# Attention operands moved earlier and in another order, and the expert weights split in the drain by ScalarE and VectorE

**Trace summary.** The page is one execution under the profiler, slowest core; times in us unless marked ns, Lnnn a source line. Parts: engine busy times, 40 slices in busy tenths (PEclk is TensorE's granted clock), DMA queues, the critical chain, the costliest instruction groups (busy, mean ns, idle before and its releaser), DMA issues. The chain is left out here.

```text
span 602.8 us, 9693 instructions
## 1 busy us (share of the span) xinstructions
PE 549.0 (91%) x3280; PEld 434.4 (72%) x3280; DVE 392.6 (65%) x776; ACT 325.7 (54%) x700; POOL 88.2 (15%) x92
## 2 busy tenths in 40 slices
PE   1769999999999999888989999986888989999997
PEld 0657777767776767487877878665766968978986
DVE  1587777777777786234444455647977995794472
ACT  2558788877888778334575645615652440440420
POOL 2060000000000020300141001012165430310000
PEclk9979999999999999989999999997999989999999
DMA  4573454454545451043222222001340000000001
GB/s 116 151 217 90 95 153 117 122 129 103 143 112 154 111 139 49 0 107 70 53 54 53 54 54 52 1 1 38 104 138 19 35 1 35 18 2 35 18 0 52
DMA packets 25618, 45.17 MB, mean 75 GB/s; under 512 B 4080, under 2 KB 11760, under 8 KB 25456
## 3 DMA queue, kind: packets, MB, share of 16 engines
q1 hardware_dynamic: 25584, 44.73, 28.2%
HBM read 17.97 MB, written 4.72 MB: 38 GB/s over the span
## 5 line engine op out<-in xcount | busy, mean ns | idle before, releaser
L628 DVE TENSOR_REDUCE smin<-score 128x1 f32<-128x768 f32 x96 | 91.9, 957 | 45.8 <-PE score L487 41.6
L562 ACT ACTIVATE prob<-score,sbias,ssc 128x768 f32<-128x768 f32 x96 | 95.4, 993 | 24.5 <-DVE sbias L631 21.5
L486 PE MATMUL score<-khh,qhl 128*128 128x384 f32 x192 | 76.1, 397 | 13.0 <-DMA qhl<-lo 8.1
L576 ACT COPY probT<-turned 128x384 f32<-128x384 f32 x144 | 63.9, 478 | 36.2 <-PE turned L499 36.2
L499 PE MATMUL turned<-ident,prob 128*128 128x128 f32 x576 | 80.9, 277 | 2.8 <-DVE probT L646 2.1
L499 PEld LDWEIGHTS turned<-ident,prob 128*128 128x128 f32 x576 | 70.1, 143 | 8.1 <-DVE probT L646 2.8
L519 PE MATMUL mixed<-probT,v_nat 128*64 128x384 f32 x360 | 67.8, 499 | 0.0
L487 PE MATMUL score<-klm,qm 128*128 128x384 f32 x192 | 66.8, 348 | 0.0
L486 PEld LDWEIGHTS score<-khh,qhl 128*128 128x128 f32 x192 | 37.5, 195 | 40.2 <-issue 33.3
L1395 PE MATMUL score<-m_h,wk_h 128*128 128x384 f32 x128 | 45.1, 353 | 8.0 <-DVE m_l L1513 4.2
L1395 PE MATMUL score<-m_l,wk_h 128*128 128x384 f32 x128 | 44.0, 343 | 0.0
(11 more groups left out here) (153 smaller groups left out, 1168.6 us busy)
## 6 DMA issues: line engine op xcount, KB each, us to landing
khh<-qhl SPq DMA_DIRECT2D x32, 192.0 KB, 3.2
qk<-in_qT_dram SPq DMA_DIRECT2D x16, 192.0 KB, 3.4
qk<-in_kT_dram SPq DMA_DIRECT2D x16, 192.0 KB, 3.4
qm<-qhl SPq DMA_DIRECT2D x16, 192.0 KB, 3.5
klm<-lo SPq DMA_DIRECT2D x16, 192.0 KB, 4.0
qhl<-lo SPq DMA_DIRECT2D x16, 192.0 KB
v_nat<-in_v_dram SPq DMA_DIRECT2D x8, 384.0 KB, 3.2
out_dram<-res SPq DMA_DIRECT2D x12, 256.0 KB, 2.0
```

What stands on the lines that cost most here:

```text
L486: pe.matmul(o, qhl[h][:, w], khh[h][:, cols(n)], start=True, stop=False)
L562: act.activation(prob[s % 2][:, :, :], score[s % 2][:, :, 0:HALF], ACT.Exp, bias=sbias[:, s % 2, :], scale=ssc[:, s % 2, :], accum_out=ssu ...
L576: act.copy(*turned_copy(p, s, half)).then_inc(probT_act, 1)
L628: dve.tensor_reduce(smin[:, b, :], score[b][:, :, 0:HALF], AX.XY, ALU.min).then_inc(min_ready, 1)
```

**Old kernel.**

- time, median of 3 runs: 604.67 us (604.61 to 606.41)
- profiled execution, its own time: 604.62 us
- its span in the profile: 602.8 us
- TensorE busy: 549.0 us (91%)
- VectorE, ScalarE, GpSimd busy: 392.6, 325.7, 88.2 us
- TensorE busy in 16 to 47 us / in 47 to 202 us: 22.15 of 31.00 / 155.00 of 155.00 us
- high part, 128x768, ScalarE (L550) / low part, VectorE (L595): 0.93 / 1.01 us
- first hash matmuls of the heads at slot 6 of step 0 / slot 0 of step 1: start at 29.72 / 47.31 us

**Reference program.**

```python
def _attn_ref(q, k, v, proj):            # B=2, H=8, S=768, D=64, 6 hash bits
    q_bucket = ...                       # from the signs of q @ proj
    k_bucket = ...
    mask = q_bucket[:, :, :, None] == k_bucket[:, :, None, :]
    scores = np.where(mask, scale * np.matmul(q, k.transpose(0, 1, 3, 2)), -1000000000.0)
    scores = scores - np.max(scores, axis=-1, keepdims=True)
    attn = np.exp(scores)
    attn = attn / (np.sum(attn, axis=-1, keepdims=True) + 1e-09)
    return np.matmul(attn, v)
# _moe_ref: gate over E=4 experts; each expert is a causal attention with
#   q = x @ wq[e], k = x @ wk[e], v = x @ wv[e], and (a @ v) @ wo[e], top 2 of 4 summed
# _moe2_ref: token shift with mu_k, mu_r; relu(xk @ w_k)**2 @ w_v, times sigmoid(xr @ w_r)
```

**Change tried.** At the start, the first query and key loads go out from two queues (SyncE's and ScalarE's), and ScalarE's queue issues the three moves of the first head's high parts as soon as they are there. In all later heads SyncE issues these three moves before it waits for the bits and the low part, and the move that overwrites the lower half of `qhl` waits for the two `khh` moves alone and goes before the bit rows. There are two `lo` tiles, one for each head of a pair, and in slot 0 of step 0 VectorE makes the low part ahead of the row minimum. GpSimd's splits of the expert weights are gone. All weights are loaded behind the moves of the last pair, into separate room, and split in slots 2 to 5 of the drain, the high parts by ScalarE and the low parts by VectorE.

```diff
--- before.py
+++ after.py
@@ -150,7 +150,7 @@
             khh = [sb(f"khh{n}", [P, S], F32R) for n in range(2)]
             qm = [sb(f"qm{n}", [P, S], F32R) for n in range(2)]
             klm = [sb(f"klm{n}", [P, S], F32R) for n in range(2)]
-            lo = sb("lo", [P, S], F32R)
+            lo = [sb(f"lo{n}", [P, S], F32R) for n in range(2)]
             bits = sb("bits", [P, QW], F32R)
             scale_qk = sb("scale_qk", [P, 1], F32)
             prob = [sb(f"prob{n}", [P, 2, HALF], F32) for n in range(2)]
@@ -167,7 +167,8 @@
             ssum = [sb(f"ssum{h}", [P, NT], F32) for h in range(2)]
             rden = [sb(f"rden{h}", [P, NT], F32) for h in range(2)]
             rinv = [sb(f"rinv{h}", [P, NT], F32) for h in range(2)]
-            w_raw = sb("w_raw", [P, DC * E * P], F32)
+            QK, VGW = DC * E * P, DC * VG
+            w_raw = sb("w_raw", [P, QK + VGW], F32)
 
             hash_loaded = sem("hash_loaded")
             hash_zeroed = sem("hash_zeroed")
@@ -273,8 +273,9 @@
             n_qk = [per_step(lambda p, h=h: (["q", "k"] if p == -1 or (scores_in(p) and p < PAIRS - 1) else []), by=16)
                     for h in range(2)]
             n_v = [Count({p: [0] for p in range(n, PAIRS, 2)}, by=16, passes=LOOPS) for n in range(2)]
-            n_moved = [per_step(lambda p, h=h: ["kk0", "kk1", "qq", "kl"] if prepares_in(p, 1 - h) else [], by=16)
+            n_moved = [per_step(lambda p, h=h: ["qq", "kl"] if prepares_in(p, 1 - h) else [], by=16)
                        for h in range(2)]
+            n_kk = [per_step(lambda p, h=h: ["kk0", "kk1"] if prepares_in(p, 1 - h) else [], by=16) for h in range(2)]
             n_bits = [per_step(lambda p, h=h: ["q", "k", "ql"] if prepares_in(p, 1 - h) else [], by=16)
                       for h in range(2)]
 
@@ -311,6 +312,17 @@
             q_d = qT.rearrange("b h d s -> (b h) d s")
             k_d = kT.rearrange("b h d s -> (b h) d s")
 
+            def weight_parts():
+                flat = [t[:, :, :, :].rearrange("p c e n -> p (c e) n") for t in (wqk_h, wqk_l)]
+                raw = w_raw[:, 0:QK].rearrange("p (c n) -> p c n", n=P)
+                q, k = slice(0, D), slice(D, P)
+                return [(flat[0][:, :, q], flat[1][:, :, q], raw[:, :, q], (w_loaded[0], 16), True),
+                        (flat[0][:, :, k], flat[1][:, :, k], raw[:, :, k], (w_loaded[0], 16), False),
+                        (wvg_h[:, :, :], wvg_l[:, :, :], w_raw[:, QK:QK + VGW].rearrange("p (c n) -> p c n", n=VG), (w_loaded[1], 16), False),
+                        *[(wo_h[:, c, :], wo_l[:, c, :], mlp_raw[c][:, :], (w_loaded[2], 16 * EC), False) for c in range(EC)]]
+
+            W_AT = {2: [0], 3: [1], 4: [2], 5: [3, 4]}
+
             def cols(half):
                 return slice(half * HALF, (half + 1) * HALF)
 
@@ -342,23 +354,24 @@
 
                     n = 1 - h
                     up, low, bit = slice(0, D), slice(D, P), slice(0, 2 * NB)
-                    qhl_, khh_, qm_, klm_ = [t[n][:, :].bitcast(F32) for t in (qhl, khh, qm, klm)]
-                    lo_, bits_ = lo[:, :].bitcast(F32), bits[:, :].bitcast(F32)
+                    qhl_, khh_, qm_, klm_, lo_ = [t[n][:, :].bitcast(F32) for t in (qhl, khh, qm, klm, lo)]
+                    if p >= 0:
+                        sp.wait_ge(hi_done, n_split(p, h, i))
+                        sp.dma_start(khh_[up], qhl_[low]).then_inc(k_moved[n], 16)
+                        sp.dma_start(khh_[low], qhl_[low]).then_inc(k_moved[n], 16)
+                        sp.dma_start(qm_[low], qhl_[up]).then_inc(operands_moved[n], 16)
                     sp.wait_ge(bits_done, n_bit(p, h, i))
-                    sp.dma_start(bit_rows[n], bits_).then_inc(bits_out, 16)
+                    sp.dma_start(bit_rows[n], bits[:, :].bitcast(F32)).then_inc(bits_out, 16)
                     sp.wait_ge(lo_done, n_split(p, h, i))
-                    sp.dma_start(khh_[up], qhl_[low]).then_inc(operands_moved[n], 16)
-                    sp.dma_start(khh_[low], qhl_[low]).then_inc(operands_moved[n], 16)
-                    sp.dma_start(qm_[low], qhl_[up]).then_inc(operands_moved[n], 16)
                     sp.dma_start(klm_[low], lo_[low]).then_inc(operands_moved[n], 16)
+                    sp.wait_ge(k_moved[n], n_kk[n](p, "kk1", i))
+                    sp.dma_start(qhl_[low], lo_[up]).then_inc(bits_moved[n], 16)
                     sp.wait_ge(bits_out, n_out(p, h, i))
                     apart = bit_rows[n].rearrange("(c r) n -> r c n", r=QD)
                     sp.dma_start(qm_[bit].rearrange("r (c n) -> r c n", c=NQ), apart[bit]).then_inc(bits_moved[n], 16)
                     sp.dma_start(klm_[bit].rearrange("r (c n) -> r c n", c=NQ), apart[2 * NB:4 * NB]).then_inc(bits_moved[n], 16)
-                    sp.wait_ge(operands_moved[n], n_moved[n](p, "kl", i))
-                    sp.dma_start(qhl_[low], lo_[up]).then_inc(bits_moved[n], 16)
-
-                load_qk(0, 0)
+
+                sp.dma_start(qk[0][0:D, :], q_d[0]).then_inc(qk_loaded[0], 16)
                 sp.wait_ge(hash_zeroed, 1)
                 sp.dma_start(hash_f[0:D, 0:NB], proj).then_inc(hash_loaded, 16)
                 sp.dma_start(hash_f[D:P, 3 * NB:4 * NB], proj).then_inc(hash_loaded, 16)
@@ -369,9 +382,6 @@
 
                 def step(p, i):
 
-                    if p == PAIRS - 1:
-                        sp.wait_ge(w_split, 1)
-                        sp.dma_start(w_raw[:, 0:DC * VG], w_vg.rearrange("p c n -> p (c n)")).then_inc(w_loaded, 16)
                     for h in range(2):
                         if scores_in(p) and p < PAIRS - 1:
 
@@ -381,16 +391,17 @@
                         if prepares_in(p, h):
                             move(p, h, i)
                         if (p, h) == (0, 0):
-                            sp.dma_start(w_raw[:, :], w_qk.rearrange("p c e n -> p (c e n)")).then_inc(w_loaded, 16)
                             load_v(1, 1)
+                    if p == PAIRS - 1:
+                        sp.dma_start(w_raw[:, 0:QK], w_qk.rearrange("p c e n -> p (c e n)")).then_inc(w_loaded[0], 16)
+                        sp.dma_start(w_raw[:, QK:QK + VGW], w_vg.rearrange("p c n -> p (c n)")).then_inc(w_loaded[1], 16)
+                        for c in range(EC):
+                            sp.dma_start(mlp_raw[c][:, :], wo.rearrange("e d n -> (e d) n")[c * P:(c + 1) * P, :]).then_inc(w_loaded[2], 16)
                     if 1 <= p < PAIRS - 1:
                         sp.wait_ge(mixed_done, n_R(p, 1, i))
                         load_v(i * 2 + (p + 1), (p + 1) % 2)
 
                 run_steps(sp, step)
-                sp.wait_ge(w_split, 2)
-                sp.dma_start(w_raw[:, 0:EC * DM].rearrange("p (c n) -> p c n", c=EC),
-                             wo.rearrange("e d n -> (e d) n").rearrange("(c p) n -> p c n", p=P)).then_inc(w_loaded, 16)
 
             @block.gpsimd
             def _(pool):
@@ -413,40 +424,17 @@
                     pool.tensor_tensor(rinv_w[:, :, h, :], ones[:, :].unsqueeze(1).broadcast_to([P, NT, D]),
                                        rinv[h][:, :].unsqueeze(2).broadcast_to([P, NT, D]), ALU.mult).then_inc(wide_ready, 1)
 
-                lots = ((wqk_h[:, :, :, :].rearrange("p c e n -> p (c e n)"), wqk_l[:, :, :, :].rearrange("p c e n -> p (c e n)")),
-                        (wvg_h[:, :, :].rearrange("p c n -> p (c n)"), wvg_l[:, :, :].rearrange("p c n -> p (c n)")),
-                        (wo_h[:, :, :].rearrange("p c n -> p (c n)"), wo_l[:, :, :].rearrange("p c n -> p (c n)")))
-
-                def split_weights(n):
-
-                    hi_, lo_ = lots[n]
-                    x = w_raw[:, 0:hi_.shape[1]]
-                    pool.wait_ge(w_loaded, 16 * (n + 1))
-                    if n == 0:
-                        xq = x.rearrange("p (c n) -> p c n", n=P)[:, :, 0:D]
-                        pool.tensor_tensor(xq, xq, minus_scale[:, :].unsqueeze(2).broadcast_to([P, DC * E, D]),
-                                           ALU.mult).then_inc(w_scaled, 1)
-                        pool.wait_ge(w_scaled, 1)
-                    pool.tensor_copy(hi_, x).then_inc(w_hi, 1)
-                    pool.wait_ge(w_hi, n + 1)
-                    pool.tensor_tensor(lo_, x, hi_.bitcast(F32), ALU.subtract).then_inc(w_split, 1)
-
                 def step(p, i):
                     if mixes_in(p):
 
                         pool.wait_ge(side_filled, n_side(p - 1, ("bit", 1) if p < PAIRS else ("R", 1), i))
                         spread(p, 1, i)
-                    if p == 0:
-                        split_weights(0)
-                    if p == PAIRS - 1:
-                        split_weights(1)
                     if scores_in(p):
                         if p >= 1:
                             pool.wait_ge(side_filled, n_side(p, ("R", 1), i))
                         spread(p, 0, i)
 
                 run_steps(pool, step)
-                split_weights(2)
 
             @block.tensor
```

(53 more changed lines are left out.)

**Forecast.** TensorE was taken as busy throughout attention steps 1 to 7, ScalarE as pacing step 0, so gains lie at the edges. Start 3.6 + low part 0.7 + step 0 5.5 + step 7 0.9 - drain 0.5 = 10.2 us: 594.5 us, range 592 to 598.

**Outcome.** The edit saved 1.7% of the run time.

| | before | changed |
|---|---|---|
| time, median | 605.54 us (604.61 to 609.04, 4 runs) | 596.17 us (595.39 to 597.65, 4 runs) |
| profiled execution, its own time / span | 604.62 / 602.8 us | 597.65 / 595.9 us |
| TensorE, VectorE, ScalarE, GpSimd busy | 549.0, 392.6, 325.7, 88.2 us | 548.3, 390.0, 329.9, 72.8 us |

The ratio is 0.9832, with a 95% interval of 0.9802 to 0.9863: faster by 1.7%, or about 10.2 us of 605.5. The medians are 9.4 us apart.

What follows compares the result with a forecast made beforehand.

Steps and rivals of the forecast that it cites:

- step 0: Attention's first step: without GpSimd's weight splits, which hold up VectorE's bias and idle ScalarE, 5.5 us come off.
- start: Before the first score: with high-part moves issued early from ScalarE's queue, the bit moves land last, about 3.6 us sooner.
- low part: At the start: the low part leaves VectorE's queue between the first two row minima, 0.7 us more gained.
- step 7: Attention step 7: the same GpSimd collision stretches VectorE's bias to 1.52 us; 0.9 us comes back.
- drain: Drain: high parts need about 5.0 us against ScalarE's 3.97 us idle, low parts end before the last store; 0.5 us charged.
- The steady steps: Attention steps 1 to 7: TensorE is busy throughout, so reordered moves are worth nothing there.

**Why the prediction came out right.**

The prediction was 594.5 us, from a gain of 10.2 us; measured were 596.17 us and a ratio that makes 10.2 us. **The main cause is that GpSimd no longer holds VectorE in step 0**: six slots (the query tiles of one head) of the attention's first step fell from 17.59 to 11.58 us, 6.0 of the 10.3 us that the trace shows up to the end of the first layer. The second cause is the earlier first score, 3.8 us. That the sum came out to a tenth is partly luck: up to the end of the first layer the terms were off by +0.5 (step 0), +0.2 (start), -0.7 (low part), -0.3 (step 7) and +0.5 us (drain), which cancel, and behind it the profiled execution lost 3.4 us that nobody forecast. By the medians the gain is 9.4 us.

**Step 0, 5.5 us forecast, 6.0 measured.** The argument was that VectorE's one-column instruction of 3.63 us stood beside a GpSimd operation of 4.52 us and starved ScalarE. The ends coincide: 38.48 + 3.63 = 42.11 us and 37.58 + 4.52 = 42.10 us. So do those of the three other stretched instructions that steps 0 and 7 of the kernel before show. Step 0 has two, which end at 35.57 us (beside a GpSimd operation that ends at 35.54 us) and at 37.50 us (with the one shown, at 37.50 us), and the bias of 1.52 us in step 7 ends at 224.47 us, GpSimd's operation beside it at 224.46 us:

```profile
33.71 1.86 DVE L610 TENSOR_SCALAR rden<-ssum 128x6 f32<-128x6 f32 x1
...
35.61 1.89 POOL L430 CAST wqk_h<-w_raw 128x2048 fp32r<-128x2048 f32 x1
...
36.73 0.77 DVE L631 SCALAR_TENSOR_TENSOR sbias<-smin 128x1 f32<-128x1 f32 x1
```

The runs part the causes. With the weight part of the change alone the six slots took 11.58 us; with the moves alone 18.65 us; with the 1 MB load back in step 0 but no GpSimd work 11.58 us; and with GpSimd's operations cut into 16 pieces each 12.16 us, although GpSimd was busy 15.4 instead of 8.9 us. So VectorE is held by the single GpSimd instruction under way, and it is the length of that instruction which costs. The Trainium skill, "SBUF — State Buffer", section "SBUF: two separate sides", says so: the port pair that VectorE and GpSimd share is "an exclusive lock, not a bandwidth split", held for the whole instruction by the one that starts first; on VectorE's side it counts instructions in a two-port mode, and those with two inputs from SBUF against a GpSimd operation that reads SBUF. With that rule the trace agrees: the bias has two inputs from SBUF, GpSimd's operations read the weights there, and the short instructions that were held end within 0.03 us of GpSimd's. The same section says that compute and DMA traffic do not slow each other in SBUF; the run with the load in step 0 agrees, with 11.58 us in both.

A small part of the 6.0 us may be TensorE's clock. While VectorE was held TensorE stood still for 3.32 and 1.84 us, and from 38.7 to 44.7 us its granted clock was near 0.50, the 1.2 GHz level; over the six slots it was 0.81 before and 1.00 in the changed kernel. Two microseconds of it, before (stretch, busy us, granted clock, DMA share, GB/s as above):

```profile
42.50:44.70 2.20, 2.07 (x7) 1.86 (x8) 1.16 (x4) 2.20 (x5) 0.38 (x1) 0.50 0.59 183
```

ScalarE was idle for 7.0 of the 17.59 us, 6.3 us of it in the two waits for the bias, so that at most some 0.8 us is left for the clock. No run separates the two; both left with GpSimd's work.

The forecast was low because it mixed two ways of counting (4.8 us of slots and 6.3 us of ScalarE's idle time). The slots of 1.97 us in the count are the mean of slots 2 to 5, at whose start the matmuls still took 0.52 instead of 0.34 us; slots 6 to 11, one high part included, in fact take 11.6 us and not 12.8. The idle time of ScalarE, which sets the pace of the step (10.6 us busy in these slots before and after), was the nearer measure.

**The start, 3.6 us forecast, 3.8 measured.** The argument was that the move over `qhl`, which released the first score, went out at 15.00 us only because it waited for four others sent behind the bits. With three of these sent from ScalarE's queue from 5.75 us on it goes out at 9.94 us, and the bit moves end the wait at 14.01 us, where the first score came at 17.78 us before. With the moves and the start alone the first score also came at 13.93 us and the kernel was 4.8 us faster by the medians. Issuing from ScalarE cost its next high part 0.35 us (7.24 to 7.59 us), which nothing waited for.

**The low part out of the first row minima, 0.7 us forecast, nothing measured.** This is the step that failed. It took VectorE's low part (1.01 us) from between the first two row minima and booked most of it as time. The distance from the first score to the first tile of slot 2 is 4.04 us in both traces (21.82 - 17.78, 18.05 - 14.01), and to slot 3 it is 6.62 us in both. Before, the low part did stand between the minima of slots 0 and 1, but slot 2 waits only for the exponential of slot 0, which was ahead of it, and by slot 3 TensorE's own transposes filled the time. I had taken a busy instruction off VectorE and not asked who waited for the one behind it.

**Step 7 and the drain, 0.9 - 0.5 = 0.4 us forecast, 0.56 measured.** The high parts took 1.16 + 1.04 + 1.07 + 1.15 us and fitted into ScalarE's idle time, so that its next copy stood at the same distance as before (4.83 and 4.82 us). VectorE's last store waits 1.01 us for TensorE as it is. So the 0.5 us charged for the drain did not arise: the high parts took 4.4 us by their durations and 4.1 us from first start to next copy, not the 5.0 us scaled from 0.93 us for 768 columns (a plain cast of 1024 columns took 1.04 us, against 1.24 by that scale). Of the 0.9 us for step 7, where GpSimd stretched one bias to 1.52 us, about 0.6 came; with the weight part alone it was 0.56 us too, with the moves alone nothing.

**The steady steps, nothing forecast, nothing measured.** From step 1 to the middle of step 7 the two traces differ by 0.01 us. With the later moves in the old order the kernel took 595.20 us, no more than the changed one. What the order is worth is one wait of 0.4 to 0.7 us at the first tile of step 1, and only because step 0 has become short enough for it to show: that stretch took 168.3 us in every kernel with the new order and in the kernel before, 168.8 to 169.0 us in the two with the old order and a short step 0.

**Behind the first layer, nothing forecast, 3.4 us lost in the profiled execution.** The gain of 10.26 us at the end of the first layer is 6.9 us at the end of the span. The two profiled executions are an unequal pair, the changed kernel's the slowest of its four and the other among the fastest of its own (604.62 us of 604.61 to 609.04). About 0.7 us is a wait for a move in the second layer, 1.1 us comes in the first products of the third, and 1.5 us in its second product. In the second product the granted clock was 0.57, that is for most of the stretch the 1.2 GHz level, behind a 1.82 us wait of TensorE for `wr_l`; the kernel before held the 2.4 GHz level in the same products, behind a wait of 1.90 us. The 4 us from the first of these products on, before and changed (columns: TensorE, its weight loads, VectorE, ScalarE and GpSimd busy, granted clock, DMA share, GB/s):

```profile
439.50:443.50 4.00, 3.98 (x17) 3.26 (x18) 1.25 (x3) 1.92 (x4) 1.28 (x1) 1.00 0.45 136
```

```profile
431.00:435.00 4.00, 4.00 (x11) 3.14 (x12) 0.97 (x2) 1.04 (x2) 1.27 (x1) 0.57 0.49 137
```

The two did the same work: 17 matmuls in 4 us there, 11 here. With the same code begun 4 us later, the layers behind took 344.3 us instead of 347.1 (343.8 before), and with only the later moves reordered 343.7 us; a kernel with the load in step 0 had the lower clock at the same place and 346.8 us. So the loss does not follow the change as such: it comes and goes with a few microseconds of timing. That rests on one profiled execution of each kernel, and what makes the dip of the clock fall there stays open. The unprofiled executions of the changed kernel have spans 1.5 to 2.3 us shorter than the profiled one, so a part of the 3.4 us is that execution's own.

**What to carry to other kernels.**

When a VectorE instruction over a few columns takes microseconds, compare its end with the end of the GpSimd instruction beside it before blaming data or traffic; moving or merely cutting GpSimd's work into short instructions gives nearly all of it back (4.9 us here from cutting alone: six slots in 12.16 us, where whole operations made them 18.65 us and none 11.58 us). Put such side work where an engine's idle gap is known and as long as the work: 4.1 us of ScalarE's went into a gap of 3.97 us at no cost. And before counting an instruction taken out of a busy engine as a gain, name the instruction that waited for what stood behind it.

**What the runs showed of the hardware.**

- Not every VectorE instruction is held. In the kernel before, the one-column TENSOR_SCALAR just ahead of the 3.63 us bias took 0.15 us inside the same GpSimd operation, and a row minimum that reads PSUM took its usual 0.94 us; held were the bias (two inputs in SBUF) and the six-column TENSOR_SCALAR (1.86 instead of 0.17 us). With the moves alone, where GpSimd's work fell elsewhere, the six-column one took 4.46 us and the low part (two inputs in SBUF) 2.25 instead of 1.01 us.
- GpSimd seems to be held in turn. Its scaling of 1024 columns took 2.31 us in the kernel before, where it began at 33.23 us with VectorE's low part under way until 33.79 us, and 1.89 us with the moves alone, where no low part was under way; its subtraction took 4.52 us before and 5.09 us with the moves alone, where it began at 29.23 us and a low part ended at 29.96 us. No run tests this by itself.
- Cutting GpSimd's operations has a price of its own on GpSimd: 15.4 us for 48 short instructions against 8.9 us for three.
- Slots 0 to 5 of step 0, the same code in all runs but for one low part, took 10.7 to 12.6 us. In the run with the load in step 0, where they took 10.7 us, the score matmuls of 384 columns took 0.34 us from 18.1 us on, in the changed kernel, with 12.0 us, 0.52 us until about 21.4 us; the granted clock of the profile reads 1.00 for both stretches. Later in step 0 of the kernel before, the same matmuls took 0.52 us where the granted clock was 0.50 (42.50 to 44.70 us). So TensorE was probably at the 1.2 GHz level at the start as well, and the profile did not show it; no run tests that, and why the level lasted longer in one kernel than in the other is open.
